# Splitting the masking and exponentials of a pair of attention units over two steps, in a fused attention, MLP and top-2 expert-attention kernel

## The diff under test

Before, in the step of the first unit of a pair, VectorE masked both units of the pair one after the other, and ScalarE took both exponentials. After, each unit is handled in its own step: the first where the pair stood, the second at the very start of the next step, ahead of that step's bank eviction. The values computed and the instructions are the same; only their order in the programs of VectorE and ScalarE differs.

```diff
--- before.py
+++ after.py
@@ -372,11 +372,9 @@
         def bank(n):
             return SC[:, 2 + n % 2, :]
 
-        def together(n, turn):
-
-            if n >= UNITS or unit(n, turn)[1] % 2:
-                return []
-            return [n] if unit(n, turn)[1] == NS - 1 else [n, n + 1]
+        def second(n, turn):
+
+            return unit(n, turn)[1] % 2 == 1
 
         def keys_of(s):
 
@@ -1025,6 +1023,8 @@
 
             def batch(st, first=False, last=False):
                 for n in range(STEPS_LAST if last else UNITS):
+                    if n < UNITS and second(n, last):
+                        exponentials(st, n, last)
                     if fill_at(n - 1, st, first, last):
                         f, shift = fill_at(n - 1, st, first, last)
                         fill_hi(st, shift, f, bank(n - 1))
@@ -1041,8 +1041,8 @@
                     for k, shift in twos_at(n, 6, first, last):
                         if not (last and shift == 0):
                             land(st, shift, k)
-                    for u in together(n, last):
-                        exponentials(st, u, last)
+                    if n < UNITS and not second(n, last):
+                        exponentials(st, n, last)
                     if n == 0 and first:
                         gate_exp(st, 0)
                     if n == GATES_AT[1] and not last:
@@ -1426,11 +1426,13 @@
 
             def batch(st, first=False, last=False):
                 for n in range(STEPS_LAST if last else UNITS):
+                    if n < UNITS and second(n, last):
+                        masked(st, n, first, last)
                     if fill_at(n - 1, st, first, last):
                         f, shift = fill_at(n - 1, st, first, last)
                         fill_lo(st, shift, f, bank(n - 1))
-                    for u in together(n, last):
-                        masked(st, u, first, last)
+                    if n < UNITS and not second(n, last):
+                        masked(st, n, first, last)
                     for w, shift in weighed(n - 1, first, last):
                         sums_lo(st, shift, w, last and shift == 0)
                     for k, shift in twos_at(n, 1, first, last):
```

## The program it belongs to

```python
def _moe2_ref(x, w_gate, wq, wk, wv, wo):      # x: (8, 576, 512), E = 4, Hd = 64
    logits = x @ w_gate
    topk = ...                                  # the 2 best experts of each token
    w = softmax(the selected logits)
    for e in range(E):
        q, k, v = x @ wq[e], x @ wk[e], x @ wv[e]
        scores = scale * (q @ k.transpose(0, 2, 1))
        scores = np.where(causal, -1000000000.0, scores)
        scores = scores - scores.max(-1, keepdims=True)
        a = np.exp(scores)
        a /= a.sum(-1, keepdims=True) + 1e-09
        ye = a @ v @ wo[e]
        out += (mask of e in topk) * w * ye
    return out
```

## The kernel as it stood

| | before |
|---|---|
| median of 3 runs | 1244.81 us (1243.69 to 1245.05) |
| profiled execution, its own time | 1243.69 us |
| profiled execution, span | 1241.9 us |
| TensorE (PE) busy over the span | 1209.7 us, 97% |
| VectorE (DVE) busy | 672.9 us, 54% |
| ScalarE (ACT) busy | 378.0 us, 30% |
| GpSimd (POOL) busy | 227.3 us, 18% |
| granted TensorE clock, mean | 0.997 |

### Profiler output for the unedited kernel

The page is one execution under the profiler, slowest core; times in us unless marked ns, Lnnn a source line. Parts: engine busy times, 40 slices in busy tenths (PEclk is TensorE's granted clock), DMA queues, the critical chain, the costliest instruction groups (busy, mean ns, idle before and its releaser), DMA issues.

```text
span 1241.9 us, 19269 instructions
## 1 busy us (share of the span) xinstructions
PE 1209.7 (97%) x7064; PEld 1003.7 (81%) x7064; DVE 672.9 (54%) x1713; ACT 378.0 (30%) x862; POOL 227.3 (18%) x252
## 2 busy tenths in 40 slices
PE   8989999999999999999999999999988999999998
PEld 7878888888888888888888888888877778888875
DVE  5785466365366365365366323321367767676762
ACT  4462131131131121121221211112244444454555
POOL 3532000000000000000000000002175565455322
PEclk9999999999999999999999999999998999999999
DMA  8741460460370270280280140160247776887652
GB/s 184 181 107 43 123 90 5 111 106 5 96 122 5 75 143 6 72 144 5 72 144 1 39 102 1 35 152 1 65 122 210 203 231 186 247 235 206 176 169 78
DMA packets 346320, 133.45 MB, mean 107 GB/s; under 512 B 242544, under 2 KB 330608, under 8 KB 346224
## 3 DMA queue, kind: packets, MB, share of 16 engines
q1 hardware_dynamic: 297984, 109.24, 37.0%
q10 hardware_dynamic: 48240, 22.94, 7.1%
HBM read 72.49 MB, written 42.86 MB: 93 GB/s over the span
## 4 chain that ended last, share of the span: by engine, by line
PE 79%; DVE 9%; DMA 4%; SPq 3%; ACT 3%; issue 1%; ACTq 0%; POOL 0%; DVEq 0%
PE hb L1471 31%; PE yb L1559 31%; PE sc L1471 8%; DMA turned<-px 3%; PE pa L1488 3%; PE ob L1717 3%; SPq L699 2%; DVE px L1400 2%; ACT prob L1024 1%; PE pa L1479 1%; DVE rrec L1393 1%; DVE prob L1418 1%; SPq L551 1%; PE sc L1683 1%; DMA vsb<-in_v_dram 1%
## 5 line engine op out<-in xcount | busy, mean ns | idle before, releaser
L1272 DVE SCALAR_TENSOR_TENSOR hid_lo<-hb,hid_hi 128x512 fp32r<-128x512 f32 x144 | 99.5, 691 | 383.1 <-ACT hid_hi L899 383.1
L899 ACT ACTIVATE hid_hi<-hb 128x512 fp32r<-128x512 f32 x144 | 85.8, 597 | 614.6 <-PE hb L1471 614.6
L1559 PE MATMUL yb<-hid_hi,w_hi 128*128 128x512 f32 x576 | 226.5, 393 | 2.4 <-DVE hid_lo L1272 2.4
L1471 PE MATMUL hb<-xn_hi,w_hi 128*128 128x512 f32 (+1 forms) x580 | 228.2, 393 | 0.0
L1471 PE MATMUL hb<-xn_lo,w_hi 128*128 128x512 f32 (+1 forms) x580 | 225.1, 388 | 0.0
L1471 PE MATMUL hb<-xn_hi,w_lo 128*128 128x512 f32 (+1 forms) x580 | 225.1, 388 | 0.0
L1559 PE MATMUL yb<-hid_hi,w_lo 128*128 128x512 f32 x576 | 224.3, 389 | 0.0
L1559 PE MATMUL yb<-hid_lo,w_hi 128*128 128x512 f32 x576 | 224.1, 389 | 0.0
L1471 PEld LDWEIGHTS hb<-xn_hi,w_hi 128*128 128x128 f32 x580 | 108.9, 188 | 25.7 <-issue 2.2
L1559 PEld LDWEIGHTS yb<-hid_hi,w_hi 128*128 128x128 f32 x576 | 108.1, 188 | 25.0 <-issue 2.8
L1471 PEld LDWEIGHTS hb<-xn_hi,w_lo 128*128 128x128 f32 x580 | 108.9, 188 | 22.8
(11 more groups left out here) (216 smaller groups left out, 1813.7 us busy)
## 6 DMA issues: line engine op xcount, KB each, us to landing
qx<-in_q_dram SPq DMA_DIRECT2D x32, 288.0 KB, 5.5
ksb<-in_k_dram SPq DMA_DIRECT2D x8, 1024.0 KB, 5.7
vsb<-in_v_dram SPq DMA_DIRECT2D x32, 256.0 KB, 4.7
stage<-in_moe_w_ch_dram SPq DMA_DIRECT2D x16, 512.0 KB, 4.0
xn_lo<-ksb SPq DMA_DIRECT2D x128, 64.0 KB, 2.0
y_scratch<-ysb SPq DMA_DIRECT2D x32, 256.0 KB, 2.9
ysb<-xsb SPq DMA_DIRECT2D x128, 64.0 KB, 2.1
out_dram<-osb SPq DMA_DIRECT2D x32, 256.0 KB, 4.0
```

What stands on the lines that cost most here:

```text
L899: act.activation(HID[f % 2][0][:], hb[f % 2][:], ACT.Relu).then_inc(sems["hhi_a"], 1)
L1272: dve.scalar_tensor_tensor(out=lo[:], in0=hb[f % 2][:], scalar=0.0, in1=plain(hi[:]), op0=ALU.max, op1=ALU.subtract).then_inc(sems["hlo_v" ...
L1471: ins = pe.matmul(dst, l, r, start=(n == 0), stop=(n == len(terms) - 1))
L1559: ins = pe.matmul(yb[j][:], l, r, start=(f == 0 and m == 0 and not first), stop=(f == FT - 1 and m == 2), skip_group_check=True)
```

## On the chip

New time over old: 1.0074, so slower.

| | before | after |
|---|---|---|
| median of 4 runs each | 1244.93 us | 1253.78 us |
| ratio, with 95% interval | | 1.0074 (1.0056 to 1.0091) |
| profiled execution, own time / span | 1243.69 / 1241.9 us | 1249.75 / 1248.0 us |
| TensorE busy | 1209.7 us | 1211.0 us |
| VectorE busy | 672.9 us | 669.0 us |

The kernel became slower by 8.85 us, between medians. The profiled execution shows 6.1 us of it; it is the shortest of the five of the changed kernel.

A forecast was written before the change was run, and what follows sets the result against it. TensorE, busy 48.49 of 50 us, was taken as the bound, others costing only through its buffer waits. Eight batches times 0.4 to 0.5 us, about 3.5 us slower, gave 1248.2 us, range 1243.5 to 1253.0.

The forecast's parts named there:

- no work moved, only waits, and slower: Second stage: no instruction added, removed or resized; VectorE and ScalarE cost time only through TensorE's buffer waits; about 3.5 us slower.
- the queue through ScalarE: Step 9: second masking starts at 1053.15 instead of 1050.77, delaying the exponential; in-order q_hi copy at 1054.15 instead of 1052.51.
- step 9 as the term that makes the sum: Step 9: bank free at about 1054.95, TensorE wants it at 1054.58; some 0.4 us of stall in each of eight batches.
- The terms behind the transpose: Step 9: 0.3 us masking, 0.1 handover, 0.6 exponential and accumulator read, then 0.37 for the q_hi copy, 0.39 for q_lo.
- the moves in steps 0, 2, 11 and 15: Reordered work in these four steps was said to meet slack; no time was added for it.
- eight equal batches: Second stage: the per-batch loss of 0.4 to 0.5 us was multiplied by eight batches, giving about 3.5 us slower.
- The two DMA terms: Step 12's late transpose adds 0 to 0.2 us; earlier transposes in steps 0, 2 and 11 could save eight times 0.3 us.
- The turned write of step 12: Step 12: transpose about 1 us late, so ScalarE's 3.79 us wait before its evictions grows; 0 to 0.2 us added.
- opposite case: Steps 0, 2, 11: DMA trips start 0.3 us earlier, eight times 0.3 us off, 1242.4 us; faster by over 0.2%: chance 0.10.

## Looking back

### Why the prediction had the direction right and the size wrong

**The measured outcome and its main cause.** The kernel went from 1244.93 to 1253.78 us (ratio 1.0074, 1.0056 to 1.0091); 1248.2 was forecast, with 1253.0 as the upper end, so the result lies outside the range. No instruction was added. In splitting each pair, the change puts the second unit's masking behind whatever VectorE has in the first unit's step, and with it the exponential and the eviction of a PSUM bank that ScalarE does next; TensorE waits for that bank. About half of the loss lies in the first of the eight batches. There its larger part is gate work of VectorE (steps 2 and 15), which now stands between two maskings: with only the pairs split whose steps hold gate work, and only in that batch, the kernel lost 0.21% (0.07 to 0.35), 2.6 us, and TensorE waited 2.02 us for the low part of k. The other half lies in the seven later batches. There the largest part is step 0, where the transpose of the batch before stands ahead: with only that pair split the kernel lost 0.47% (0.27 to 0.66), and TensorE waited six times for the low part of q, 5.3 us in all; with all pairs of those batches split but that one, no such wait was left and the loss was 0.15% (0.04 to 0.26), with 4.1 us of waits for the eviction of an output, against 2.1 before.

**Right: no work moved, only waits, and slower.** The prediction said that VectorE and ScalarE cost time only where TensorE waits for a bank. TensorE's busy time is 1209.7 and 1211.0 us; its waits in batches 1 to 6 went from 4.6 to 8.0 us.

**Right: the queue through ScalarE.** The prediction had the second masking of step 9 behind the transpose, the exponential behind the masking and the copy of q_hi behind the exponential; the trace shows that order, with the masking 3.16 us after the step's first scores (3.19 by the prediction's numbers). TensorE: Matmul & The Clock Gate, in the spec table, of the Trainium skill calls the queues of ScalarE and VectorE strictly first in, first out; the trace agrees: ScalarE sat idle 1.76 us, until 1057.53, ahead of the exponential, and the copy of q_hi, whose projection TensorE had finished by 1056.58, did not overtake it.

**Wrong: step 9 as the term that makes the sum.** 0.4 us of stall were forecast in every batch. The output product that follows moved from 4.62 to 4.73 us after the scores of the step: 0.11 us. The terms behind the transpose were too long: q_hi was forecast 1.0 us after the start of the masking and came 0.70 us after it (0.39 us after the exponential's start, where 0.6 was put), so q_lo ended 4.68 us after the scores and not some 5.0. With only the pair of step 9 split the kernel still lost 0.17% (0.01 to 0.32), 2.1 us of the 3.5 forecast, but by a wait that the sum did not hold: TensorE waited 3.9 us for evictions of outputs in six batches, against 2.1 before. In the longest of them ScalarE had waited 2.79 us for a turned write ahead of the eviction, against 1.84 before. Why that write landed later is not shown; its transpose stood 2.01 us after the scores of step 9 in both traces.

**Wrong: the moves in steps 0, 2, 11 and 15 were said to meet slack, and were put at nothing. This is the step that failed.** Step 0 had none: in the trace of before TensorE starts the projection at 1074.96 and q_lo runs until 1074.91. The prediction shows no row of that place for its slack. After, counted from the first masking of the step (1072.23 before, 1075.86 after), q_lo ended 0.91 us later, and TensorE waited 0.74 us; in the other batches up to 1.1 us. In the first batch steps 2 and 11 had none either: behind step 2 q_lo started 12.03 instead of 10.23 us after the first scores, and in step 11 TensorE's wait for a bank of scores grew from 1.44 to 2.72 us.

**Wrong: eight equal batches.** One batch was read and multiplied by eight. With only the first batch split the loss was 0.35% (0.19 to 0.52), 4.4 us; with only the other seven split 0.32% (0.17 to 0.46), 4.0 us. The gate pair of step 15 shows the difference: in batches 1 to 6 no cost was seen (ratio 0.9999, 0.9983 to 1.0014), as there ScalarE stood in a wait of 3.79 us for a turned write and VectorE idled 2.42 us before k_lo. At the same place of the first batch TensorE waited for k_lo 0 to 0.9 us in the five kernels that leave that batch alone, 1.48 us with all but the gate pairs split, 2.02 us with the gate pairs alone, and 3.30 and 3.31 us with all. The length of the first batch, from its first scores to those of batch 1, shows it in the traces: 39.3 to 41.7 us in the five kernels that leave its order alone, 40.9 us with all but the gate pairs split, 43.4 to 44.4 us in the three kernels that split its pair of step 15 (and those of steps 0 and 2 with it).

**The clock was not in the sum.** In the first batch a wait is followed by a stretch at the lower clock. Behind the wait of 3.31 us the granted clock was 0.56 from 950 to 955 us, where the kernel before had 1.00. The mean clock over the timed runs was 0.9926 with only the first batch split (10 runs), 0.9956 before (30 runs) and 0.9951 with only the later batches split (12 runs). By an estimate from these, 0.0030 of 1250 us, at most 3.7 us of the 4.4 us that the first batch lost went through the clock; for the later batches it is 0.0005 of 1250 us, 0.6 us. No kernel was run that would separate the clock from the waits.

**The two DMA terms.** The turned write of step 12 was to lengthen ScalarE's wait of 3.79 us by up to 0.2 us; it was 3.00 us after. The forecast's opposite case was that transposes start earlier and shorten a DMA trip. In the first batch TensorE's wait for a turned tile does fall, from 3.51 to 0.72 us, but not by a shorter trip: the weighted sums behind it start 36.18 us after the first scores instead of 34.87. The tile came 1.3 us later and TensorE itself some 4 us later. A wait that shrinks is no gain when the engine only arrives later.

**Open.** How the first batch's loss (4.4 us, of which 2.6 with the gate pairs) divides over its steps was not measured pair by pair; its gate pairs of steps 0, 2 and 15 were only split together. The ratios of the two halves of batches 1 to 7 (1.0047 and 1.0015) add up to more than that of both together (1.0032); the intervals are too wide to tell an interaction from chance. By TensorE's waits in batches 1 to 6 the halves add up and are closer to each other: 2.9 us more than before with the pair of step 0 alone, 2.5 with the others, 5.4 with both. That step 0 weighs more rests on the ratios.

### What to carry to other kernels

Where a reordering delays one item of an in-order engine, follow the queue behind it to every buffer that the bottleneck engine waits for, and read the slack at each such place in the trace: a start that follows its releaser by 0.05 us has none. Read the first and last repetitions apart from the middle ones; here one batch of eight, in which VectorE had gate work in three more steps and GpSimd still prepared weights, lost as much as the other seven. Before spreading work over two steps, look at what else stands between those steps on the same engine.

### What the runs showed of the hardware

In the first batch of the kernel after, the gate operation of VectorE on 128x20 elements that starts at 940.10 took 1.56 us; in a later batch of the kernel before the same operation took 0.18 us:

```profile
1061.74 0.18 DVE L1365 TENSOR_TENSOR gate<-v,gmx 128x20 f32<-128x20 f32 x1
```

During the long one GpSimd was in an operation that ended at 941.63, as VectorE's did at 941.66 (timeline of the kernel after):

```profile
939.26 2.37 POOL L849 TENSOR_TENSOR wo_lo<-wo_in,wo_hi 128x1024 fp32r<-128x1024 f32 x1
```

SBUF — State Buffer, section "Who interferes with whom", of the Trainium skill says that a VectorE instruction with two SBUF inputs contends with a GpSimd instruction that reads SBUF; both are of that kind here, and the trace agrees. It makes gate work a costly thing to place ahead of a masking while GpSimd is busy: 15.11 of the 22 us from 928 to 950 us of the first batch in the kernel before.

TensorE's clock, too, belongs to the first batch: from 955 to 1200 us the granted clock is 1.00 in all ten traces, and in the 40 us behind that it is 0.91 to 1.00, in kernels that split the first batch and in kernels that do not. In the kernel before, after the wait of 3.51 us, the weighted sums took 4.32 us, against 2.27 us for the same 20 matmuls in the kernel after, where the wait ahead of them was 0.72 us; the granted clock from 940 to 945 us was 0.50 before, the lower level of 1.2 GHz, and 1.00 after. The kernel after has its low stretches elsewhere: 0.85 and 0.81 from 910 to 920 us, 0.76 from 935 to 940 us behind a wait of 2.72 us, and 0.76 and 0.56 from 945 to 955 us behind the wait of 3.31 us; there a matmul over 256 columns took 0.41 us, against 0.28 us at full clock. So the waits of that batch cost more than their own length, part of it in batch 1, and differently from run to run: with its order unchanged the first batch took 39.3 us in one trace and 41.7 in another, and batch 1, with only the first batch split and its own order unchanged, took 43.4 us against 40.1 in the kernel before.
